# The attention numerator on four column tiles of TensorE, with 66 moving columns

### Which function is being tuned?

```python
def phi(x):
    proj = np.einsum('bhsd,df->bhsf', x, w_phi)
    proj = proj - np.max(np.abs(proj), axis=-1, keepdims=True)
    return np.concatenate([np.exp(proj), np.exp(-proj)], axis=-1)
q_p, k_p = (phi(q), phi(k))                     # B=4, H=8, S=576, head 64 -> 256 features
kv = np.einsum('bhsf,bhsd->bhfd', k_p, v)
z = np.sum(k_p, axis=2)
num = np.einsum('bhsf,bhfd->bhsd', q_p, kv)
den = np.einsum('bhsf,bhf->bhs', q_p, z)[..., None] + 1e-06
x = num / den
# then _moe_ref(x): 8 experts x 4 slots, w1 512x1024, w2 1024x512
# then _moe2_ref(x): 8 experts, each over all 2304 tokens
```

### What was edited?

Each numerator matmul with weights of 128 (or 64) token columns becomes four (or two) matmuls with 32 token columns each, which write to 32 partitions of the same PSUM bank and so use different column tiles of the array. All of them read the same moving operand. That operand is 66 columns wide instead of 96 (65 are needed), and the four heads lie 66 columns apart in the bank, for `divide` as well.

```diff
-NW = 96
+NW = 66
+QW = 32
@@ in numer(), for each of 4 heads h and 2 feature halves c
                         col = UP * P * a + S * r + P * i
                         o = (2 * a + c) * KVW + VW * r
-                        ins = M(ps[6 + i % 2][0:m, NW * h:NW * h + NW], qp[:, c, col:col + m], kv_sb[:, o:o + NW], start=(c == 0), stop=(c == 1))
+                        for w in range(0, m, QW):
+                            ins = M(ps[6 + i % 2][w:w + QW, NW * h:NW * h + NW], qp[:, c, col + w:col + w + QW], kv_sb[:, o:o + NW], start=(c == 0), stop=(c == 1))
                 ins.then_inc(num_ready, 1)
```

### What did one profiled run look like?

The page is one execution under the profiler, slowest core; times in us unless marked ns, Lnnn a source line. Parts: engine busy times, 40 slices in busy tenths (PEclk is TensorE's granted clock), DMA queues, the critical chain, the costliest instruction groups (busy, mean ns, idle before and its releaser), DMA issues.

```text
span 1193.6 us, 17265 instructions
## 1 busy us (share of the span) xinstructions
PE 1174.0 (98%) x6617; PEld 983.1 (82%) x6617; DVE 516.9 (43%) x1044; ACT 338.1 (28%) x734; POOL 11.2 (1%) x25
## 2 busy tenths in 40 slices
PE   6999999999899999999999999999999999999998
PEld 6999999945666788888888888888888888888887
DVE  6666677341555443433443343334334333433332
ACT  4444454311411223332222222122222222221110
POOL 2000000000100000000000000000000000000000
PEclk9999999999999999999999999999999999999999
DMA  6222235899667310100110010001001100100111
GB/s 124 61 60 59 62 77 179 320 349 389 232 212 229 80 44 18 45 9 1 36 36 1 10 44 18 2 27 44 1 1 44 28 1 18 36 1 18 44 44 53
DMA packets 76324, 91.29 MB, mean 76 GB/s; under 512 B 42464, under 2 KB 42592, under 8 KB 76256
## 3 DMA queue, kind: packets, MB, share of 16 engines
q1 hardware_dynamic: 76256, 90.34, 24.3%
HBM read 81.41 MB, written 4.72 MB: 72 GB/s over the span
## 4 chain that ended last, share of the span: by engine, by line
PE 95%; DMA 2%; DVE 2%; SPq 0%; ACT 0%; issue 0%; ACTq 0%
PE ps L1147 22%; PE ps L1146 22%; PE ps L1145 22%; PE ps L910 6%; PE ps L1131 6%; PE ps L881 5%; PE ps L892 1%; PE ps L868 1%; PE ps L869 1%; PE ps L870 1%; PE ps L1027 1%; PE ps L844 1%; PE ps L1093 1%; DMA wslot<-in_moe_w_dram 1%; PE ps L1049 1%; PE ps L965 1%
## 5 line engine op out<-in xcount | busy, mean ns | idle before, releaser
L1147 PE MATMUL ps<-w2hl,hsp 128*128 128x512 f32 x1152 | 452.8, 393 | 0.0
L1146 PE MATMUL ps<-w2hl,hsp 128*128 128x512 f32 x1152 | 451.2, 392 | 0.0
L1145 PE MATMUL ps<-w2hl,hsp 128*128 128x512 f32 x1152 | 449.4, 390 | 0.0
L765 DVE SCALAR_TENSOR_TENSOR hsp<-ps,hsp 128x384 fp32r<-128x384 f32 x384 | 192.0, 551 | 525.3 <-ACT hsp L529 525.3
L529 ACT ACTIVATE hsp<-ps 128x384 fp32r<-128x384 f32 x384 | 163.1, 491 | 651.6 <-PE ps L1131 651.6
L1147 PEld LDWEIGHTS ps<-w2hl,hsp 128*128 128x128 f32 x1152 | 216.4, 188 | 46.0
L1146 PEld LDWEIGHTS ps<-w2hl,hsp 128*128 128x128 f32 x1152 | 216.5, 188 | 42.5
L1145 PEld LDWEIGHTS ps<-w2hl,hsp 128*128 128x128 f32 x1152 | 216.8, 188 | 42.2 <-issue 0.3
L773 DVE SCALAR_TENSOR_TENSOR acc<-ps,p_cur,acc 128x512 f32<-128x512 f32 x126 | 93.5, 742 | 12.8 <-PE ps L1147 12.8
L910 PE MATMUL ps<-kv_sb,qp 128*128 128x96 f32 (+1 forms) x640 | 73.3, 268 | 0.5 <-ACT kv_sb L425 0.5
L881 PE MATMUL ps<-vbd,kp 128*128 128x130 f32 x576 | 71.0, 275 | 0.9 <-ACT kp L438 0.9
(11 more groups left out here) (165 smaller groups left out, 732.3 us busy)
## 6 DMA issues: line engine op xcount, KB each, us to landing
wslot<-in_moe_w_dram SPq DMA_DIRECT2D x68, 512.0 KB, 11.0
w1late<-in_moe_w_dram SPq DMA_DIRECT2D x56, 256.0 KB, 5.6
w2raw<-in_moe_w_dram SPq DMA_DIRECT2D x56, 256.0 KB, 2.7
qst<-in_q_dram SPq DMA_DIRECT2D x8, 576.0 KB, 4.6
kst<-in_k_dram SPq DMA_DIRECT2D x8, 576.0 KB, 4.7
vbd<-in_v_dram SPq DMA_DIRECT2D x32, 144.0 KB, 3.5
out_dram<-acc SPq DMA_DIRECT2D x16, 256.0 KB, 2.0
a_all<-ast SPq DMA_DIRECT2D x28, 128.0 KB, 2.4
```

Source lines behind the costliest of these rows:

```text
L765: V.scalar_tensor_tensor(out=hsp[par][:, 1, ft, :], in0=hidden_bank(n, ft)[:, :CH], scalar=0.0, in1=hsp[par][:, 0, ft, :].bitcast(FP32), o ...
L1145: M(ps[4 + tt][:, :], hi, w[:, 0, ft, :], start=(ft == 0), stop=False)
L1146: M(ps[4 + tt][:, :], hi, w[:, 1, ft, :], start=False, stop=False)
L1147: ins = M(ps[4 + tt][:, :], lo, w[:, 0, ft, :], start=False, stop=(ft == FT - 1))
```

### How fast was the old version?

| | |
|---|---|
| time, median of 3 runs | 1196.35 us (1196.18 to 1196.94) |
| span of the profiled execution | 1193.6 us |
| PE busy | 1174.0 us (98%), 6617 matmul records |
| PEld busy | 983.1 us (82%) |
| DVE busy | 516.9 us (43%) |
| ACT busy | 338.1 us (28%) |
| chain that ended last | PE 95%, DMA 2%, DVE 2% |
| numerator, L910, in the chain | 6% |
| L910 MATMUL | x640, 73.3 us busy, mean 268 ns |

### Faster or slower?

Slower: a run takes 1.4% more time than it did.

The changed kernel takes 1212.61 us (median of 4, 1209.72 to 1216.86) where the kernel before took 1196.64 us beside it: a ratio of 1.0137 (95% interval 1.0119 to 1.0154), 16 us slower. The forecast was 1184 us, faster.

The account below looks back on a forecast made before the run. Attention was taken as bound by unbroken TensorE, then VectorE in the k stretch. Gains of 10 to 12 us over seven units and 3 to 4 in the last, less 2 for DMA: 1196.35 - 12 = 1184 us; adverse case near 1209, no range.

Parts of the forecast that it names:

- what a column tile's record costs: Attention numerator on TensorE: 14 to 16 ns a record, so a full tile falls from 1.76 us to 0.9 to 1.0 us.
- The short tile: The 64-row numerator tile in attention: 32 records after the change, falling from 1.47 us to about 0.5 us.
- The warning case of 35 ns a record: Attention numerator: TensorE can't keep up 14 ns, a full tile takes 2.24 us, kernel near 1209 us; no chance given.
- 1.3 to 1.9 us gained in each unit of the loop: Numerators interleaved with k's projection: only this much gained a unit, 10 to 12 us over seven units.
- the next limit in the stretch where k is projected: VectorE's divides, shifts and small subtractions, about 12 us of the 12.90 us stretch, become the limit there.
- the last unit: Its numerators stand alone, 8.85 us; at about 1.0 us a tile, 3 to 4 us are gained.

### Why was the prediction wrong?

The forecast was 1184 us against 1196; the kernel took 1212.6 us.

**The main cause: TensorE waited for its own code.** This cost stands nowhere in the prediction, which counted records on TensorE and never the instructions that its loop would hold. Splitting each numerator matmul into four raised the body of its attention loop, which covers two units, from about 1038 to 1870 instructions (from 4.1 to 7.3 blocks of code, 16 KB each), and such a body no longer stays on the core. At the two jumps back TensorE stood still for 4.9 and 4.7 us, in the last pass for 3.4 us, and in the straight code behind the loop for another 5.8 us (0.47, 1.25, 0.24 and 3.84 us), some 19 us in all, and 2.5 us more in four shorter waits inside the passes; the code queue moved 72 blocks instead of 48. With the loop written over one unit instead of two, all tiles kept, the kernel took 1201.2 us instead of 1212.6; with full-width weights in the straight code as well, 1197.9 us. The kernel before, with the same loop over one unit, stayed at 1196.2 us. And with 64-wide tiles, where two units a pass took 1192.6 us, three units a pass, the same matmuls in the same order, took 1200.8 us and had a 4.5 us stall at the jump; the rest of those 8.2 us came mostly behind the loop, from a longer wait for a transfer and the lower clock after it, and whether the fetched code caused that is open.

**Half right: what a column tile's record costs.** It was read from 31 short matmuls with 8 moving columns as 14 to 16 ns, which made a full tile 0.9 to 1.0 us. Measured 17 ns and 1.07 us, from 1.76 us. That it came so near is in part luck: the 0.44 us that the 31 take together include the last record's own length, about 0.18 us, so the starts were only some 9 ns apart, and nothing was set down for 66 columns in place of 8. The short tile was put at 0.5 us because it has half the records; it takes 1.05 us, for its records share two column tiles and not four. And from its old 1.47 us the width alone brings it to 1.09 us. So TensorE saved about 3.2 us a unit and not 4. The warning case of 35 ns a record, with its 1209 us, came near the time but by another road: the records were fast, and the engine had nothing to issue.

**Wrong: 1.3 to 1.9 us gained in each unit of the loop.** VectorE was rightly named as the next limit in the stretch where k is projected, but its length was put at about 12 us from its own operations. The stretch takes 13.9 us in the kernel before and in the changed one, for VectorE also waits 0.7 to 0.85 us twice for ScalarE copies that stand behind exponentials which had waited for VectorE. A faster TensorE shortens none of that. So with the loop over one unit, where no code is missing, a unit went from 27.08 to 26.8 us only, and 66 columns on full-width weights, without any tile, gave the same 26.79 us and 1194.1 us. The prediction took VectorE's busy time and left out the idle time that belongs to its ring with ScalarE. With the copies put ahead of the exponentials the stretch fell to 11.8 us and a unit to 24.9 us: 1186.2 us with 32-wide tiles (loop over one unit, full-width weights behind it), 1181.1 us with 64-wide ones. The same order took the kernel before only to 1196.0 us, since TensorE had no gap there. The two limits, TensorE's 27.08 us and the ring's 26.8 us, lay within 0.3 us of each other.

**Wrong in sign here: the last unit.** 3 to 4 us were to be gained where the numerators stand alone. With 32-wide tiles in straight code, while DMA is busy with weights, 128 records run in 2.4 us and then code is missing for up to 3.8 us. Full-width weights there, on the kernel with the loop over one unit, were 3.3 us faster. Tiles of 64, half as many instructions for 1.09 us a full tile, had no stall: 5.3 us instead of 8.85 us, of which 1.7 to 3 us were lost again to the transfer of the left-over rows.

**Left out: the clock.** Behind a stall, and behind some of the new 0.5 and 1.2 us waits, TensorE's granted clock is at 1.2 GHz for some us. After the first stall 14 records took 3.0 us instead of 1.57 us. With the loop over one unit and full-width weights behind it, units with such a stretch took 27.96 us instead of 26.78 us. Over the whole changed kernel the granted clock was 0.987, against 0.998 before; an estimate from these two is up to 0.011 x 1215 = 13 us of full-speed time, an upper bound, since TensorE stood still in part of it. Stalls and clock together exceed the 16 us; against them stands what the numerators got cheaper, about 3.2 us in each of eight units.

What stays open: the second mixture's loop has 960 matmuls a pass, at two instructions each (one load, one matmul) 7.5 blocks without its waits, and it is fetched all the time (8 blocks between 534 and 751 us in the kernel before), and yet shows no stall at its jump. Its matmuls take about 0.23 us each, so the engine may well have enough queued to bridge the fetch; no run tested that. Nor was the exact length between 5.5 and 7.3 blocks found at which a body stops staying.

### What carries over to other kernels?

Before a matmul inside a loop is split, count the instructions of the loop body on that engine: fp32 counts four for each matmul, and here a body of more than seven blocks cost some 4.5 to 5 us at every jump back, more than the split saved in six full tiles. Prefer the coarsest split that gives the gain (two tiles of 64 took 1.09 us for a full tile of output, four of 32 took 1.07). And when an engine is relieved, look at the next limit's whole cycle with the waits in it, not at its busy time: a wait on a third engine stays. Neither the lighter TensorE nor the new order was worth anything in the loop by itself; together they took 1.9 us off a unit.

### What did the runs show of the hardware that was not expected?

- TensorE keeps a loop body of about 5.5 blocks of code (16 KB each) without fetching again, but not one of 7.3; a jump back to a block that has gone cost 4.5 to 4.9 us behind the numerator matmuls. Where between the two lengths the limit lies no run shows.
- In straight code, matmul records of 17 ns with their loads run through a block in about 2 us (an estimate: 128 records and their loads, 256 instructions), faster than code came in (stalls of 2.4 to 3.8 us while weights streamed in); at 37 ns a record there was no stall.
- With 66 moving columns a full tile of output takes 1.07 us on four column tiles of 32 (64 records) and 1.09 us on two of 64 (32 records); a half-height tile takes 1.05 us on two of 32 (32 records) and 1.08 us on one of 64 (16 records). Each is 16 records for each column tile used, about 67 ns apiece, so a tile of output of half the height took as long.
- Waits of 0.5 to 1.2 us on TensorE were at times followed by some us at 1.2 GHz, 1.2 us lost in a unit; in the kernels whose longest wait in a unit was about 0.3 us the clock stayed at 1.00 throughout the loop.
